# A list of token places moved from the routing program into the experts' program, and a weight load moved behind the first gathers

## What was changed

The 36 matmuls that make `place_rows`, and the copy of their sum, leave the routing program. TensorE now runs them at the head of the third program, ahead of the first transposes, into a bank that is free there, and VectorE copies the sum after the expert table. So that their operand outlives routing, `digits` moves into the buffer kept for later, where it shares its place with the gate's digits. The sync engine stores `place_rows` when it is copied, and loads the next expert's lower weights only once the first three gathers have landed (`s_rows`).

```diff
@@ routing @@
-                for t in range(TB):
-                    for v in range(2):
-                        last = nc.tensor.matmul(place_rows_ps[:, :], digits[:, t, v, :], lanes[:, t, :],
-                                                start=(t == 0 and v == 0), stop=(t == TB - 1 and v == 1))
-                last.then_inc(s_inv, 1)
...
                 nc.vector.tensor_copy(places[:, :], place_ps[:, :])
-                dve.wait_ge(s_inv, 2)
-                nc.vector.tensor_copy(place_rows[:, :], place_rows_ps[:, :])
...
-                nc.gpsimd.memset(digits[:, :, :, :], 0.0).then_inc(s_clear, 1)
+                nc.gpsimd.memset(digits[:, :, 0:2, :], 0.0).then_inc(s_clear, 1)
@@ feed_forward, sync @@
+                sp.wait_ge(s_prow, 1)
                 sp.dma_start(places_dram.rearrange("(h q) o -> h (q o)", q=P), kept["place_rows"][:, :]).then_inc(s_stored, 16)
+                sp.wait_ge(s_rows, 16 * GROUPS)
                 sp.dma_start(w_raw[:, 0:8, :], io["w"][1, :, 0:8]).then_inc(s_raw1, 16)
                 sp.wait_ge(s_table, 1)
                 sp.wait_ge(s_stored, 16)
@@ feed_forward, tensor @@
+                for t in range(TB):
+                    for v in range(2):
+                        last = nc.tensor.matmul(bank[5][0:COLS, 0:P], kept["digits"][:, t, v, :], kept["lane_hot"][:, t, :],
+                                                start=(t == 0 and v == 0), stop=(t == TB - 1 and v == 1))
+                last.then_inc(s_inv, 1)
                 transposes(0, (0, 1, 2, 3))
                 windows(pe, window, False)
                 pe.wait_ge(s_ghot, 1)
                 for t in range(TB):
-                    last = nc.tensor.matmul(gate_ps, kept["lane_hot"][:, t, :], kept["gate_digits"][:, t, :, :],
+                    last = nc.tensor.matmul(gate_ps, kept["lane_hot"][:, t, :], kept["digits"][:, t, :, 0:TB],
                                             start=(t == 0), stop=(t == TB - 1))
@@ feed_forward, vector @@
                 expert_table()
+                dve.wait_ge(s_inv, 1)
+                nc.vector.tensor_copy(kept["place_rows"][:, :], bank[5][0:COLS, 0:P]).then_inc(s_prow, 1)
                 x_lo(0, range(KD))
@@ feed_forward, gpsimd @@
                     pool.wait_ge(s_gpart, 5)
+                    pool.wait_ge(s_inv, 1)
                     nc.gpsimd.tensor_tensor(
-                        kept["gate_digits"][:, :, :, :], kept["high_hot"][:, :, :].unsqueeze(2).broadcast_to([P, TB, 3, TB]),
+                        kept["digits"][:, :, :, 0:TB], kept["high_hot"][:, :, :].unsqueeze(2).broadcast_to([P, TB, 3, TB]),
                         parts[:, :, 0:3].unsqueeze(3).broadcast_to([P, TB, 3, TB]), ALU.mult).then_inc(s_ghot, 1)
```

More of the change, by code:

```diff
@@ L688, in routing @@
     s_raw1, s_raw2, s_whi, s_wlo1, s_wlo2 = splits
-    lanes, high, ex, count, firsts, place_rows = (kept[k] for k in ("lane_hot", "high_hot", "gate_exp", "expert_count",
-                                                                    "expert_first", "place_rows"))
+    lanes, high, ex, count, firsts, digits = (kept[k] for k in ("lane_hot", "high_hot", "gate_exp", "expert_count",
+                                                                "expert_first", "digits"))
     with ExitStack() as ctx:
@@ L702, in routing @@
         place_ps = psum("place_ps", [P, COLS])
-        place_rows_ps = psum("place_rows_ps", [COLS, P])
         buf("kept_for_later", [P, KEPT])
@@ L718, in routing @@
         lo = buf("pos_low", [P, TB], BF16)
-        digits = buf("token_digits", [P, TB, 2, COLS], BF16)
         s_ones = sem("ones_ready")
@@ L840, in _ @@
                 nc.gpsimd.tensor_tensor(
-                    digits[:, :, :, 0:TB], high[:, :, :].unsqueeze(2).broadcast_to([P, TB, 2, TB]),
+                    digits[:, :, 0:2, 0:TB], high[:, :, :].unsqueeze(2).broadcast_to([P, TB, 2, TB]),
                     rules[:, R_DIGITS:R_DIGITS + 2 * TB].rearrange("q (t v) -> q t v", v=2).unsqueeze(3)
@@ L910, in feed_forward @@
         s_next = sem("next_places_loaded")
+        s_inv = sem("places_inverted_by_rows")
+        s_prow = sem("place_rows_ready")
         s_stored = sem("ordered_tokens_stored")
@@ L1473, in program @@
         for name, shape, dt in (("lane_hot", [P, TB, P], BF16), ("high_hot", [P, TB, TB], BF16),
-                                ("gate_parts", [P, TB, 4], BF16), ("gate_digits", [P, TB, 3, TB], BF16),
+                                ("gate_parts", [P, TB, 4], BF16), ("digits", [P, TB, 3, COLS], BF16),
                                 ("gate_exp", [P, TB, E], F32), ("gate_sum", [P, TB], F32), ("gate2", [P, TB], F32),
```

## The computation

```python
# attention: batch 4, heads 8, 576 positions, head size 64
scores = scale * q @ k.T
scores = where(scores >= max(scores) - tau, scores, -1e9)
x = softmax(scores) @ v                      # 2304 tokens x 512
# experts: 8, hidden size 1024, one expert for each token
logits = x @ w_gate
expert_idx = argmax(logits, axis=1)
gate_w = softmax(logits)[expert_idx]
for e in range(8):
    xe = x[expert_idx == e]
    out[expert_idx == e] = gate_w * (relu(xe @ w1[e]) @ w2[e])
# last layer: hidden size 1536
result = ((out @ w_a) * (out @ w_b)) @ w_out
```

## The kernel as it stood

| | us |
|---|---|
| median of 3 runs | 1073.71 |
| the profiled execution | 1075.62 |
| its span | 1073.9 |
| TensorE busy in the span | 998.6 (93%) |
| VectorE, ScalarE, GpSimd busy | 475.4, 441.1, 302.5 |

### Its profile

The page is one execution under the profiler, slowest core; times in us unless marked ns, Lnnn a source line. Parts: engine busy times, 40 slices in busy tenths (PEclk is TensorE's granted clock), DMA queues, the critical chain, the costliest instruction groups (busy, mean ns, idle before and its releaser), DMA issues.

```text
span 1073.9 us, 19103 instructions
## 1 busy us (share of the span) xinstructions
PE 998.6 (93%) x6812; PEld 880.5 (82%) x6813; DVE 475.4 (44%) x992; ACT 441.1 (41%) x782; POOL 302.5 (28%) x212
## 2 busy tenths in 40 slices
PE   4899999999954989999989899999999999999995
PEld 3666666667634989999889899999999999999995
DVE  6888888888853233344432342212212222222111
ACT  5877777777830244444544352112111121121110
POOL 4444543554332513555554430100100100100101
PEclk9999999999985999999999999999999999999998
DMA  4121323132503334544544621000000000000000
GB/s 172 65 98 56 129 78 120 65 131 77 210 23 125 133 119 164 202 175 162 179 165 185 257 102 31 30 1 30 30 1 30 29 0 29 29 0 1 30 1 29
DMA packets 36386, 93.75 MB, mean 87 GB/s; under 512 B 9263, under 2 KB 26436, under 8 KB 31740
## 3 DMA queue, kind: packets, MB, share of 16 engines
q1 hardware_dynamic: 23004, 54.41, 14.3%
q0 software_dynamic: 8160, 32.72, 8.6%
q10 hardware_dynamic: 5184, 6.10, 1.7%
HBM read 78.49 MB, written 14.72 MB: 87 GB/s over the span
## 4 chain that ended last, share of the span: by engine, by line
PE 60%; issue 3%; DVE 2%; DMA 2%; ACTq 1%; ACT 1%; POOL 0%; SPq 0%; DVEq 0%; POOLq 0%
PE bank L981 15%; PE bank L982 15%; PE bank L983 15%; PE bank L1106 5%; PE bank L1108 5%; PE bank L1107 4%; DVE weights_lo L1207 1%; PE bank L1041 1%; DMA rows<-token_rows,ordered_token 1%; DMA tile_y<-ordered_yT 1%; ACTq L935 1%; DVE h_lo L1219 0%; ACT h_hi L1150 0%; DVE x_lo L1213 0%; ACTq L1167 0%
## 5 line engine op out<-in xcount | busy, mean ns | idle before, releaser
L981 PE MATMUL bank<-tile_y_hi,weights_hi 128*128 128x384 f32 x576 | 194.5, 338 | 2.9 <-DVE tile_y_lo L1231 2.9
L982 PE MATMUL bank<-tile_y_lo,weights_hi 128*128 128x384 f32 x576 | 194.7, 338 | 0.0
L983 PE MATMUL bank<-tile_y_hi,weights_lo 128*128 128x384 f32 x576 | 194.3, 337 | 0.0
L1246 DVE TENSOR_TENSOR ab<-bank,a_sb 128x384 f32<-128x384 f32 x72 | 40.2, 558 | 301.7 <-ACT a_sb L1179 301.7
L1179 ACT COPY a_sb<-bank 128x384 f32<-128x384 f32 x72 | 34.5, 479 | 317.4 <-PE bank L983 317.4
L1423 POOL DMA_INDIRECT out<-out_sb,token_at x18 | 17.7, 984 | 396.4 <-DVE out_sb L1239 392.8
L486 ACT ACTIVATE exp<-scores,negmax_tau 128x576 f32<-128x576 f32 x144 | 103.3, 744 | 47.7 <-DVE negmax_tau L582 46.8
L582 DVE TENSOR_REDUCE negmax_tau<-scores 128x1 f32<-128x576 f32 x144 | 105.1, 755 | 21.9 <-PE scores L336 20.7
L275 POOL TENSOR_TENSOR qk_lo<-raw_qk,qk_hi 128x704 fp32r<-128x704 f32 (+2 forms) x45 | 74.8, 1664 | 138.8 <-ACT qk_hi L507 138.8
L981 PEld LDWEIGHTS bank<-tile_y_hi,weights_hi 128*128 128x128 f32 x576 | 108.6, 189 | 5.7 <-DVE tile_y_lo L1231 3.0
L982 PEld LDWEIGHTS bank<-tile_y_lo,weights_hi 128*128 128x128 f32 x576 | 108.6, 189 | 3.2
(11 more groups left out here) (182 smaller groups left out, 1959.2 us busy)
## 6 DMA issues: line engine op xcount, KB each, us to landing
weights_raw<-in_w SPq DMA_DIRECT2D x10, 2048.0 KB, 8.5
weights_raw<-in_w POOLq DMA_DIRECT2D x10, 2048.0 KB, 7.8
raw_qk<-in_qk SPq DMA_DIRECT2D x15, 1040.0 KB, 5.0
values<-in_vg SPq DMA_DIRECT2D x16, 392.0 KB, 3.1
tile_y<-ordered_yT SPq DMA_DIRECT2D x6, 768.0 KB, 5.2
token_rows<-work SPq DMA_DIRECT2D x16, 256.0 KB, 2.5
ordered_yT<-y ACTq DMA_DIRECT2D x7, 540.0 KB, 4.5
ordered_yT<-y ACTq DMA_DIRECT2D x2, 684.0 KB, 5.4
```

What stands on the lines that cost most here:

```text
L981: nc.tensor.matmul(out, wh, ah, start=first, stop=False)
L982: nc.tensor.matmul(out, wh, al, start=False, stop=False)
L983: return nc.tensor.matmul(out, wl, ah, start=False, stop=last)
L1246: nc.vector.tensor_tensor(g[f % 2][:, :], b_ps[f % 2], a_sb[f % 2][:, :], ALU.mult).then_inc(s_g, 1)
```

## A guess before measuring

TensorE was taken to wait on a chain from the places' copy through routing's end, gathers and transfer to the transposes. Gains of 4.05 and 4.5 us make 8.55, less 0.3 for delays: 8.2 us, so 1065.5 us (range 1062.5 to 1069.5).

## Timing with the edit

New time over old: 0.9946, so faster.

| | us |
|---|---|
| before, median of 15 runs beside the changed kernel | 1076.73 (1069.36 to 1082.19) |
| after, median of 15 runs | 1069.61 (1067.29 to 1073.48) |
| ratio after to before | 0.9946, 95% interval 0.9927 to 0.9966 |
| after, the profiled execution | 1069.31 |
| its span | 1067.7 |

The change makes the kernel faster by 0.54%, which is 5.8 us on the 1073.71 us known before the prediction (1073.71 x 0.0054; by the interval 3.7 to 7.8 us). The kernel before spreads over 13 us between runs, so the ratio says more than the two medians.

A forecast was written before the change was run, and what follows sets the result against it.

The forecast's parts named there:

- End of routing: Before the first gather: with the second copy gone from routing, gathers start at 324.0 us instead of 328.06, 4.05 us earlier.
- Transfer of the last gather: First window's third gather: with the weights held back it lands in 4.6 us instead of 9.10, 4.5 us less.
- Given back: Second window: list queues behind the weights, rows land near 347 us, wanted near 350; 0.3 us counted for small delays.
- The slow side: Second window's list waits behind the weights, holding TensorE up by more than 10 us, about 1077 us; chance of slower 0.03.

## Looking back

### Why the prediction was wrong

The forecast was 1065.5 us (range 1062.5 to 1069.5), that is 8.2 us faster; measured were 5.8 us (ratio 0.9946, 0.9927 to 0.9966). The direction was right, and so was the way: both parts bring the first landing forward. The gain was too large because one transfer was given the wrong price. The time beside it, 1069.61 us, lies 0.1 us above the range; the kernel before also read 3 us higher there (1076.73 against 1073.71 us).

**Main cause of the gain.** TensorE sat idle until the first gathered rows had landed, and this moment came 5.83 us earlier (first transpose at 334.11 instead of 339.94 us). It takes both parts of the change. With the list moved and the weights still sent at once, the first transpose gained 1.1 us and the kernel 0.18%; with the weights held back alone, 1.7 us and 0.27%; with both, 5.8 us and 0.54%. That the parts need each other is shown by the first transposes; the two ratios alone add up to 0.45%, which lies inside the interval of the whole change. The weights, 2 MB, fill the DMA engines until 335 to 336 us if they are sent at once, and the last rows of the gathers land 3 to 4 us after them, both with the list moved and without. With the weights held back in both kernels, moving the list brings the first transpose from 338.21 to 334.11 us, 4.1 us. Only with the weights out of the way is an earlier gather an earlier landing.

**End of routing: right.** It was forecast that the gathers start 4.05 us earlier; they start 4.14 us earlier. The 36 matmuls and the copy end at 327.41 us in the experts' program, forecast 327.5, long before rows land.

**Transfer of the last gather: the step that failed.** I took 9.10 us less 4.6, the median of the later gathers, for a gain of 4.5 us. It measured 7.43 us, a gain of 1.67. The median mixed two kinds of transfer: two gathers of 128 rows in each window, and a last one of 86, and it is the last that TensorE waits for. The 86-row one occupies two of 16 DMA engines (busy share 0.12 and two packets in flight while it finishes alone). The weights beside it cost 1.7 to 2.1 us of the 9.10 (it took 7.43 and 7.01 us with them held back), not the whole 4.5. Fetching 96 rows instead of 86 in the changed kernel brought its landing from 7.43 to 3.27 us, the first transpose to 330.12 us and the kernel to 0.9885 of the time before. The 2.8 us by which this term was too large is the whole miss at the first transpose (8.55 us forecast, 5.83 measured).

**Given back: too small, by the same term.** I counted 0.3 us, with 3 us of slack at the second window. Of the 5.83 us, 4.4 were left when the second window's first transposes ended (354.64 against 359.05 us), so 1.4 us were given back. That window's gathers started 8.9 us after the first transpose, where 8.5 were forecast; but its 86-row gather took 8.10 us, where I had again taken 4.6, and used the slack up. Its rows landed at 353.77 us, and TensorE could not go on before. The 1.4 us are 0.5 us of idle time, 0.2 us that six transposes take longer behind a wait, and 0.7 us because the first window ran 5.6 us at the slow clock (granted 0.50, 1.2 GHz) instead of 4.0 us. The clock was not the cause: in the changed kernel with the weight load on ScalarE's queue the slow stretch was 4.1 us, the wait 1.0 us, and TensorE went on at 353.89 us all the same. In that kernel the list of the second window, no longer behind the weights in their queue, took 7.57 us to land instead of 4.24, so it is the shared engines, not the queue, that hold it. The Trainium skill, page "DMA: Bandwidth & Descriptors", section "Issuing engines are not separate DMA queues", states that transfers started by the scalar, sync and GpSimd engines run on the same 16 DMA engines and interleave, so that using several issuers saves only issue time. The trace agrees: the list was issued 3.4 us earlier and its gather started at 342.93 us instead of 343.04.

**The slow side**, at which the late list would cost more than 10 us, did not come: that wait was 0.5 us.

What stays open: which packets of weights and rows take turns on an engine was not tried; why the 86-row gather takes 7.0 to 7.4 us for the first window and 8.1 to 8.3 us for the second was not tried either; the kernel with the weights held back alone gained 2.9 us, of which its second window shows 0.5 at most; and the further gain of the 96-row kernel beyond the second window was not taken apart.

### What to carry to other kernels

Where a transfer set is awaited as a whole, price its slowest member by its own shape, not the median of its line; a DMA share near 1/8 in the stretch before the landing says that two of 16 engines are working. Fetching a few rows more, so that the count divides over all engines, can be faster than fetching just what is used. Before you take work off a chain that ends in a transfer, ask what the transfer shares the engines with: the same earlier issue gained 1.1 us with a 2 MB load in flight (first transpose at 338.81 instead of 339.94 us) and 4.1 us with that load held back (334.11 instead of 338.21 us).

### What the runs showed of the hardware

- A gather of 86 rows of 2 KB took 7.0 to 7.4 us from issue to landing for the first window and 8.1 to 8.3 us for the second, with two gathers of 128 rows ahead of it and nothing larger beside it. One of 96 rows took 3.27 us in the first of these places. The issue took 1.49 us on GpSimd against 0.97 us.
- The same 86-row gather took 9.10 us with 2 MB of weights issued 3.2 us ahead of it, and 12.16 us with them issued 1.2 us behind it (326.60 and 327.83).
- A 1.5 KB load beside 2 MB of weights took 4.24 us on the weights' queue and, with the two on different queues and the load issued 3.4 us earlier, 7.57 us; with nothing large beside it, 2.2 us.
- After the change the granted clock was 1.00 at 329 us, right after 4 us of 36 small matmuls, and back at 0.50 at 331 us, before TensorE had its next work. The burst does not decide it: with 96 rows fetched, the clock stayed at 0.50 from 327 to 331 us after the same 4 us of matmuls.
- The first window ran at the slow clock for 4.0 us before the change, 5.6 us after it, 4.1 us with the weights on ScalarE's queue, and 4.0 us with 96 rows fetched, though it began with the same matmuls each time.
